# Copies within SBUF moved from GpSimd to SyncE's transfers, values read as loaded, and another order at the final layer

### Which function is being tuned?

```python
mask = q_assign[:, :, :, None] == k_assign[:, :, None, :]
scores = scale * np.matmul(q, k.transpose(0, 1, 3, 2))
scores = np.where(mask, scores, -1000000000.0)
attn = softmax(scores)                       # max, exp, sum, divide
x = attn @ v                                 # then heads side by side: [1536, 512]
...
h = np.maximum(x[mask] @ w1[e], 0.0)         # for each expert e and choice k
out[mask] += top2_w[mask, k, None] * (h @ w2[e])
...
h = np.maximum(np.maximum(x @ w1, x @ w2), x @ w3)   # the final layer, 768 wide
return h @ w_out
```

### What does the change do?

GpSimd's two doublings a head become two transfers of 192 KB each from SBUF to SBUF, issued by SyncE; the copy of the values goes, and TensorE reads them where they were loaded, so a head's values are loaded only when the head before it in that buffer has been multiplied. In the last expert slot and the final layer the order of instructions changes on TensorE, ScalarE and VectorE.

```diff
@@ -195,7 +195,6 @@
         attn = ExitStack()
         qk = [sb(f"qk{h}", [P, QT, 2 * D + MARKS], at=attn) for h in range(2)]
         vals = [sb(f"vals{h}", [P, QT, D], at=attn) for h in range(2)]
-        v_rows = [sb(f"v_rows{h}", [P, QT, D], at=attn) for h in range(2)]
         qkT = [sb(f"qkT{h}", [P, S], at=attn) for h in range(2)]
 
         q_top = [sb(f"q_top{h}", [AUG, S], F32R, at=attn) for h in range(2)]
@@ -268,7 +267,6 @@
         s_hi = sem("qkT_high_parts_ready")
         s_dup = sem("qkT_high_parts_doubled")
         s_low = sem("qkT_low_parts_ready")
-        s_vsp = sem("v_rows_ready")
         s_fold = sem("fold_ready")
         s_pv = sem("outT_in_psum")
         s_outT = sem("outT_copied")
@@ -498,24 +496,41 @@
                 dst = x_pd[bass.ds(b, 1), bass.ds(hp, 1)].rearrange("b u p t n -> p (b u t) n")
                 sp.dma_start(dst, x_pair[:]).then_inc(s_xst, 16)
 
+            def double_high(h, head):
+
+                sp.wait_ge(s_hi, 2 * head + 1)
+                sp.dma_start(q_hl[h][0:D, :].bitcast(F32), q_top[h][0:D, :].bitcast(F32)).then_inc(s_dup, 16)
+                sp.wait_ge(s_hi, 2 * head + 2)
+                sp.dma_start(k_top[h][0:D, :].bitcast(F32), k_lh[h][D:P, :].bitcast(F32)).then_inc(s_dup, 16)
+
+            def second_values(u):
+
+                sp.wait_ge(s_pv, 4 * u + 2)
+                load_v(1, 2 * u + 1)
+
             def next_pair(u):
                 first = isinstance(u, int)
 
 
                 sp.wait_ge(s_mfull, HEADUSES if first else USES * u + (PROLOGUE + FIRST_USES - USES - 3))
                 load_qk(0, 2 * u + 2)
-                sp.wait_ge(s_vsp, 2 * u + 1)
-                load_v(0, 2 * u + 2)
+                double_high(1, 2 * u + 1)
+                if not first:
+                    second_values(u)
                 sp.wait_ge(s_mfull, PROLOGUE + 3 if first else USES * u + (PROLOGUE + FIRST_USES - USES + 4))
                 load_qk(1, 2 * u + 3)
                 if not first:
                     store_x(u - 1)
-                sp.wait_ge(s_vsp, 2 * u + 2)
-                load_v(1, 2 * u + 3)
-
+                double_high(0, 2 * u + 2)
+                sp.wait_ge(s_pv, 4 * u + 4)
+                load_v(0, 2 * u + 2)
+
+            double_high(0, 0)
             next_pair(0)
             with sp.Fori(1, PAIRS - 1) as u:
                 next_pair(u)
+            double_high(1, 2 * PAIRS - 1)
+            second_values(PAIRS - 1)
             store_x(PAIRS - 2)
             store_x(PAIRS - 1)
 
@@ -574,26 +589,6 @@
             pool.tensor_tensor(w_gn[:, :, 0:D], fold.unsqueeze(1).to_broadcast([P, H, D]),
                                zeros[:, 0:1].unsqueeze(2).to_broadcast([P, H, D]), ALU.add).then_inc(s_fold, 1)
 
-            def copy_v(h, head, count):
-                pool.wait_ge(s_v[h], 16 * (count + 1))
-                if not isinstance(count, int) or count:
-
-                    pool.wait_ge(s_pv, 4 * count - 2 + 2 * h + 2)
-                pool.tensor_tensor(v_rows[h][:], vals[h][:],
-                                   zeros[:, 0:QT * D].rearrange("p (t d) -> p t d", t=QT), ALU.add).then_inc(s_vsp, 1)
-                pool.wait_ge(s_vsp, head + 1)
-
-            def double_high(h, head):
-
-                zero = zeros[0:D, 0:1].to_broadcast([D, S])
-                pool.wait_ge(s_hi, 2 * head + 1)
-                pool.tensor_tensor(q_hl[h][0:D, :], q_top[h][0:D, :].bitcast(F32), zero, ALU.add).then_inc(s_dup, 1)
-                pool.wait_ge(s_dup, 2 * head + 1)
-                zero = zeros[D:P, 0:1].to_broadcast([D, S])
-                pool.wait_ge(s_hi, 2 * head + 2)
-                pool.tensor_tensor(k_top[h][0:D, :], k_lh[h][D:P, :].bitcast(F32), zero, ALU.add).then_inc(s_dup, 1)
-                pool.wait_ge(s_dup, 2 * head + 2)
-
             def add_logits(h, u):
 
                 for half in range(2):
@@ -606,23 +601,15 @@
                     pool.tensor_tensor(dst, dst, gl_head[:, half], ALU.add).then_inc(s_gladd, 1)
 
             pool.wait_ge(s_fold, 1)
-            double_high(0, 0)
-            copy_v(0, 0, 0)
-
-            def pair(u, last):
-                double_high(1, 2 * u + 1)
-                copy_v(1, 2 * u + 1, u)
-                if not isinstance(u, int) or u:
+
+            def pair(u):
+                if not isinstance(u, int):
                     add_logits(1, u - 1)
-                if not last:
-                    double_high(0, 2 * u + 2)
-                    copy_v(0, 2 * u + 2, u + 1)
                 add_logits(0, u)
 
-            pair(0, False)
-            with pool.Fori(1, PAIRS - 1) as u:
-                pair(u, False)
-            pair(PAIRS - 1, True)
+            pair(0)
+            with pool.Fori(1, PAIRS) as u:
+                pair(u)
             add_logits(1, PAIRS - 1)
 
 
@@ -731,7 +718,7 @@
             def head_ready(head, marked):
 
                 pe.wait_ge(s_hi, 2 * head + 2)
-                pe.wait_ge(s_dup, 2 * head + 2)
+                pe.wait_ge(s_dup, 32 * head + 32)
                 pe.wait_ge(s_low, 2 * head + 2)
                 pe.wait_ge(s_top, 2 * head + 2)
                 pe.wait_ge(s_mfree, marked + 1)
@@ -783,12 +770,12 @@
 
                 pe.wait_ge(s_pta, SLOTS * u + HT * (g + 1) + 1)
                 pe.wait_ge(s_ptd, SLOTS * u + HT * (g + 1) + 1)
-                pe.wait_ge(s_vsp, 2 * u + g // 2 + 1)
+                pe.wait_ge(s_v[g // 2], 16 * (u + 1))
 
                 pe.wait_ge(s_outT, 4 * u + g + 1)
                 for kt in range(QT):
                     half = kt % 2
-                    mm = pe.matmul(pv_bank[half * D:(half + 1) * D, 0:HALF], v_rows[g // 2][:, kt, :],
+                    mm = pe.matmul(pv_bank[half * D:(half + 1) * D, 0:HALF], vals[g // 2][:, kt, :],
                                    probsT[:, g % 2, kt, :], start=(kt < 2), stop=(kt >= QT - 2))
                 mm.then_inc(s_pv, 1)
 
@@ -900,12 +887,12 @@
                                           two[0][:, kc], two[1][:, kc], kc == 0, kc == KC - 1)
                     mm.then_inc(s_rowp, 1)
                 turn_next(after, loaded)
-                turn_h(i, h, 1)
                 if not after:
                     pe.wait_ge(s_lhot, 2)
                     for t in range(2):
                         mm = pe.transpose(xp_bank(0)[:, t * P:(t + 1) * P], last_hot[:, t, :], ident)
                     mm.then_inc(s_lsp, 1)
+                turn_h(i, h, 1)
                 second_layer(k, 1, lambda c: h + c // 2 + 1 + 2)
 
             def unit(i, after):
@@ -1010,7 +997,7 @@
 
                 act.wait_ge(s_mfree, turned + 1)
                 if not (isinstance(head, int) and head < 2):
-                    act.wait_ge(s_dup, 2 * head - 2)
+                    act.wait_ge(s_dup, 32 * head - 32)
                 act.activation(q_top[h][0:D, :], qkT[h][0:D, :], ACT.Copy, scale=SCALE).then_inc(s_hi, 1)
 
             def k_high(h, head):
@@ -1144,9 +1131,9 @@
                     act.copy(last_sel[:], xp_bank(0)[:, 0:RT].rearrange("p (t r) -> p t r", t=2)).then_inc(s_lsel, 1)
 
                     act.wait_ge(s_split_d, 8 * TILES + 8)
-                    for i in (0, 1):
-                        ffn_high(i, 0)
-                        ffn_high(i, 1)
+                    ffn_high(0, 0)
+                    ffn_high(0, 1)
+                    ffn_high(1, 0)
                 else:
                     rows_high(k + 1, after)
                     split_high(k + 1, 2)
@@ -1165,6 +1152,7 @@
             small(UNITS, 3 * UNITS, 10 * UNITS, 0)
 
 
+            ffn_high(1, 1)
             ffn_high(2, 0)
             ffn_high(2, 1)
             act.sem_inc(s_fc1, 2)
@@ -1450,6 +1438,8 @@
             dve.sem_inc(s_split_d, 8)
             dve.sem_inc(s_hl, 2)
             dve.sem_inc(s_yd, 1)
+            dve.sem_inc(s_fmx, 2)
+            dve.sem_inc(s_fyd, 1)
 
             def split_low(j, c):
                 dve.wait_ge(s_split_a, 8 * j + c + 1 + 8)
@@ -1513,9 +1503,9 @@
                                       hT_hi[:, 4 * half:4 * half + 4, 0:P].bitcast(F32),
                                       ALU.subtract).then_inc(s_hl, 1)
                 if last:
-                    for i in (0, 1):
-                        ffn_low(i, 0)
-                        ffn_low(i, 1)
+                    ffn_low(0, 0)
+                    ffn_low(0, 1)
+                    ffn_low(1, 0)
                 else:
                     rows_low(k + 1, after)
                     split_low(k + 1, 2)
@@ -1580,12 +1570,11 @@
                                       ALU.subtract).then_inc(s_fxl, 1)
 
             combine_first()
+            ffn_low(1, 1)
             combined_low(0)
             for i in (2, 3):
                 ffn_low(i, 0)
                 ffn_low(i, 1)
-            dve.sem_inc(s_fmx, 2)
-            dve.sem_inc(s_fyd, 1)
 
             def last_layer(g, last):
                 for gc in range(GC):
```

### What does the profiler show before the change?

One profiled execution on the slowest core, in us unless ns is written; L12 is line 12 of the kernel. 1 busy time (PEld: TensorE's weight loads), 2 busy tenths in 40 slices (PEclk: granted clock), 3 DMA queues, 4 the chain that ended last, 5 costly groups with the idle time before them and its releaser, 6 DMA issues.

```text
span 936.6 us, 17302 instructions
## 1 busy us (share of the span) xinstructions
PE 872.7 (93%) x5783; PEld 755.0 (81%) x5783; DVE 594.5 (63%) x929; ACT 485.6 (52%) x842; POOL 157.0 (17%) x162
## 2 busy tenths in 40 slices
PE   4999999999999169999999999999996999999998
PEld 3768777777776158998989989898884999999997
DVE  4887887887886848767667576676758323323321
ACT  3777777777776327647556475564645111111111
POOL 2322332232230012011020110201103011011000
PEclk9999999999999569999999999999997999999999
DMA  5112112112100469978779687796775022022000
GB/s 117 27 43 52 42 38 54 42 27 66 42 1 17 136 211 307 319 225 292 245 230 306 224 262 265 234 296 216 249 295 157 13 67 62 5 68 67 1 23 23
DMA packets 119662, 125.62 MB, mean 134 GB/s; under 512 B 45521, under 2 KB 90705, under 8 KB 119633
## 3 DMA queue, kind: packets, MB, share of 16 engines
q1 hardware_dynamic: 112944, 102.69, 35.2%
q0 software_dynamic: 6688, 22.55, 7.4%
HBM read 110.80 MB, written 14.42 MB: 134 GB/s over the span
## 4 chain that ended last, share of the span: by engine, by line
PE 83%; DVE 10%; issue 4%; DMA 1%; ACT 1%; DVEq 0%; SPq 0%; POOL 0%; ACTq 0%; POOLq 0%
PE ps L827 20%; PE ps L829 19%; PE ps L828 19%; PE ps L791 6%; PE ps L774 5%; PE ps L743 3%; PE ps L745 3%; PE ps L719 2%; PE ps L820 2%; PE ps L708 2%; DVE probsT L1328 1%; PE ps L705 1%; DVE negmax L1308 1%; DVE crank L1274 1%; DVE ffn_w_lo L1475 1%
## 5 line engine op out<-in xcount | busy, mean ns | idle before, releaser
L1456 DVE TENSOR_TENSOR w_lo<-raw,w_hi 128x1024 fp32r<-128x1024 f32 x152 | 182.7, 1223 | 72.1 <-ACT w_hi L1086 71.4
L1086 ACT CAST w_hi<-raw 128x1024 fp32r<-128x1024 f32 x152 | 156.3, 1051 | 49.8 <-PE ps L829 49.7
L827 PE MATMUL ps<-xT_hi,ffn_w_hi 128*128 128x256 f32 x432 | 123.0, 285 | 3.5 <-DVEq L1587 3.5
L828 PE MATMUL ps<-xT_lo,ffn_w_hi 128*128 128x256 f32 x432 | 122.9, 285 | 0.0
L829 PE MATMUL ps<-xT_hi,ffn_w_lo 128*128 128x256 f32 x432 | 122.9, 284 | 0.0
L1308 DVE TENSOR_REDUCE negmax<-ps 128x1 f32<-128x768 f32 x96 | 91.6, 954 | 35.0 <-PE ps L745 30.1
L827 PE MATMUL ps<-xT_hi,w_hi 128*128 128x256 f32 x384 | 109.6, 285 | 2.5 <-DVE xT_lo L1464 1.9
L828 PE MATMUL ps<-xT_lo,w_hi 128*128 128x256 f32 x384 | 109.4, 285 | 0.0
L829 PE MATMUL ps<-xT_hi,w_lo 128*128 128x256 f32 x384 | 109.3, 285 | 0.0
L827 PE MATMUL ps<-w_hi,hT_hi 128*128 128x512 f32 x248 | 98.2, 396 | 0.0
L1025 ACT ACTIVATE probs<-ps,negmax 128x768 f32<-128x768 f32 x96 | 86.7, 903 | 21.8 <-DVE negmax L1308 18.0
(11 more groups left out here) (196 smaller groups left out, 1670.3 us busy)
## 6 DMA issues: line engine op xcount, KB each, us to landing
raw<-in_moe_w SPq DMA_DIRECT2D x152, 512.0 KB, 4.6
expert_out<-y_sb POOLq DMA_DIRECT2D x12, 512.0 KB, 3.6
f_raw<-in_ffn_w SPq DMA_DIRECT2D x3, 1536.0 KB, 13.9
qk<-in_q SPq DMA_DIRECT2D x16, 192.0 KB, 2.8
qk<-in_k SPq DMA_DIRECT2D x16, 192.0 KB, 3.2
vals<-in_v SPq DMA_DIRECT2D x16, 192.0 KB, 3.3
x<-x_pair SPq DMA_DIRECT2D x8, 384.0 KB, 3.1
out<-y_sb SPq DMA_DIRECT2D x6, 512.0 KB, 2.8
```

What stands on the lines that cost most here:

```text
L827: pe.matmul(dst, a_hi, b_hi, start=first, stop=False)
L828: pe.matmul(dst, a_hi, b_lo, start=False, stop=False)
L1086: act.copy(w_part(0, c), raw[:, c, :]).then_inc(s_split_a, 1)
L1456: dve.tensor_tensor(w_part(1, c), raw[:, c, :], w_part(0, c).bitcast(F32), ALU.subtract).then_inc(s_split_d, 1)
```

### How fast was the old version?

| what | value |
| --- | --- |
| time, median of 3 | 942.58 us (942.33 to 942.74) |
| the profiled execution: its own time, its span | 938.38 us, 936.6 us |
| busy: TensorE, its weight loads | 872.7 us (93%), 755.0 us (81%) |
| busy: VectorE, ScalarE, GpSimd | 594.5 us (63%), 485.6 us (52%), 157.0 us (17%) |
| attention; routing; experts; final layer | to 305 us; to 338 us; to 710 us; to the end |
| transfers of 192 KB (q, k, v of a head), issue to landing | 2.8, 3.2 and 3.3 us, median |
| VectorE's q_hl, 15 between 20 and 290 us | 951 ns shortest, 1318 median, 1752 longest |
| VectorE's first mark of the clusters (qk, L1283), in the chain of waits | between 0.55 and 1.25 us |
| one head: ScalarE's k_lh until TensorE wants the doubled parts | two slots on, where a slot takes 2.9 us |

### What was expected?

TensorE was taken to bound the kernel between 60 and 290 us, VectorE the final layer. Terms 3 + 0.5 + 3.9 = 7.4 us off 942.6 gave 935.2 us, range 930.5 to 939.5.

### Faster or slower?

The kernel now needs 1.4% less time.

| what | before | after |
| --- | --- | --- |
| time, median of 4 | 942.46 us (940.2 to 942.74) | 928.28 us (927.29 to 929.57) |
| ratio, 95% interval | | 0.9855 (0.9838 to 0.9872) |
| profiled execution: its own time, span | 938.38 us, 936.6 us | 929.57 us, 927.7 us |
| busy: TensorE, VectorE, GpSimd | 872.7, 594.5, 157.0 us | 873.1, 575.5, 85.8 us |
| attention ends (start of z_abs) | 305.58 us | 298.78 us |

The change saves 14.2 us, 1.5%: the right way, but about twice the forecast and outside its range. The two traces are only 8.9 us apart, because the profiled execution of before was 4.1 us faster than its median.

What follows compares the result with a forecast made beforehand.

Steps and rivals of the forecast that it cites:

- the term for attention, 3 us: Attention: with GpSimd idle VectorE recovers time, seen by the path once per pair and limited by TensorE's idle time; 3 us.
- 0.6 us a head: Attention: what VectorE was expected to win back with GpSimd idle, about 0.6 us a head, some 9 us in all.
- the undisturbed marking: Attention: VectorE's marking of the clusters, said to vary between 0.55 and 1.25 us where it meets GpSimd.
- TensorE's idle time, 4.8 us: Attention, 60 to 290 us: the gain cannot exceed TensorE's idle time, some 4.8 us, 3.7 of them waiting for probsT copies.
- The start, 0.5 us: Start of the kernel: a further gain of 0.5 us, added to the 3 us for attention.
- The final layer, 3.9 us: Final layer, where VectorE is the path: moving one ffn_low half and giving signals early save 3.9 us together.
- one weight half of VectorE's (1.7 us): Final layer: one of four ffn_low halves moves behind the combination, into the wait for the transposes; about 1.7 us.
- VectorE's late signals (2.2 us): Final layer: signals freeing TensorE's banks stand behind four more ffn_low halves; giving them early saves 2.2 us.
- The way to slower: Attention: doublings queued on SyncE arrive about 1 us late at 15 heads, about 954 us; chance of slower 0.04.

### Why was the prediction wrong?

**The cause of the 14.2 us.** In the kernel before, VectorE's instructions with two SBUF operands were held, that is stretched until GpSimd's instruction had ended, when they started while GpSimd was reading SBUF for its doublings and value copies, and TensorE then had to wait for VectorE, in the first three heads and in every second one behind them. Additions of the size of GpSimd's three instructions, which nobody waits for, brought the changed kernel from 928.28 back to 942.51 us (with VectorE held even more often than in the kernel before: its q_hl took 1542 ns on average, not 1217); the two of the doublings' size alone brought it to 933.94; memsets in place of all three left it at 928.76. The reordering at the final layer is the smaller part: with it alone undone the kernel took 932.45 us, still 9.0 below the 941.43 of the kernel before that was timed beside it.

**The step that failed: the term for attention, 3 us.** The prediction let VectorE recover from GpSimd's disturbance by 0.6 us a head, let the path see that only once per pair of heads, and capped it by TensorE's idle time. The mechanism was named rightly, and so, from the fourth head on, was where it bites, once per pair; in the first three heads it bites each time. But the traces show 9.1 us of attention gained, against a second trace of the kernel before that was taken later, of an execution of 941.58 us (6.8 against the first trace, of 938.38). Three things in that term were off.

- VectorE's recovery was put at 0.6 us a head and measured at 1.23. The prediction looked at q_hl and at the marking (qk). It left out crank, VectorE's instruction that ranks the matching clusters just before they are marked. Its mean of 830 ns stood in the same list (348 in the changed kernel), and it is held by 1.26 us in exactly the heads that lose time from 98 us on; in the first three and the last it is q_hl, at 1.66 to 1.83 us. The prediction also took 0.55 us for the undisturbed marking, which is 0.26. Only the spread shows crank: of before's eleven cranks between 90 and 290 us the median is 352 ns and the longest 1609.
- The gain was capped by TensorE's idle time, 4.8 us between 60 and 290 us. The cap does not hold: from 52 us on to the last k_lh, VectorE's subtraction once a head that gives the pace, the changed kernel is 7.3 us shorter than the second trace of before (224.20 against 231.51). The lengths of overlapping products hide stalls. In that second trace of before, three transposes of probs follow three others that should have let them start at about 247.37 (247.04 and three steps of 0.11 us):

```profile
247.04 0.55 PE L774 MATMUL ps<-cst,probs 128*128 128x128 f32 x3
248.06 0.55 PE L774 MATMUL ps<-cst,probs 128*128 128x128 f32 x3 [0.47 <-DVE probsT L1328]
```

  They start 0.69 us late, and the profile books 0.47 us of idle time; by the same 0.22 us, as an estimate, a stall of under 0.2 us would not be booked at all. In the 90 us from 200 us on, before was idle for 2.0 us and lost 1.1 us in each of 2.5 pairs, 2.8 us, against the changed kernel.
- The attention of the first trace was itself 2.3 us faster than that of the second, whose execution was 0.9 us from the median. A sum from one trace was set against a median 4 us above it.

**The start, 0.5 us.** Crank is no longer held there (0.36 us against 0.78), but the gain was spent: the transfer that doubles k was issued at 13.43 us, behind fifteen loads that SyncE issues first, and landed 4.2 us later, and TensorE waited 2.09 us for it. Its first score came at 17.69 us, in the second trace of before at 17.61. The prediction did not look at what stood ahead of the first doubling in the queue.

**The final layer, 3.9 us.** The prediction moved one weight half of VectorE's (1.7 us) out of the way and let TensorE start without VectorE's late signals (2.2 us). Both parts were right in kind: from TensorE's last expert product to the first of the final layer it took 13.29 us before and 9.56 now, 3.73 us less. Of the half's 1.7 us, the combination of the experts' outputs starts 1.49 us sooner after that product. The signals' 2.2 us came only in part: between the end of VectorE's second xT_lo, the low part of the final layer's input, and the product there were 2.2 us before and 0.5 now. Another 0.5 us was not forecast: the eight transposes in between took 1.10 us at a granted clock of 1.00 and not 1.97 at 0.50. Then 0.5 to 0.8 us went back, as TensorE stayed at the lower clock (granted 0.50, 1.2 GHz) for about 5.2 us of products instead of 3.3; leaving the clock out was a miss of its own, and about 3.0 us remain. The medians of the two kernels that differ only in this order are 4.2 us apart; that they lie near the forecast 3.9 is in part luck.

**The way to slower**, a SyncE queue that delivers the doubled parts late, did not come about: after the start TensorE waited for no transfer in the changed kernel's attention, and the doublings landed in a median of 2.5 us while the data were wanted some 6 us after their parts were made.

What stays open: the traces account for 12.0 us of the 14.2. The rest lies in how far the profiled executions are from the medians (0.9 us below for before, 1.3 above for the changed kernel), and no trace says in which stage. Nor is it known why the final order is worth 3.0 us by the traces and 4.2 by the medians.

### What carries over to other kernels?

Work handed to GpSimd is not free because GpSimd is idle: look for VectorE instructions with two SBUF operands that run beside it, and compare the longest with the shortest of each, not the means. An instruction of 0.35 us that takes 1.6 in every second round, and ends just behind another engine's, is held, and what it costs is read from the pace of the loop, not from the idle time of the busiest engine. A transfer inside SBUF on SyncE's queue, or no copy at all, takes GpSimd's reading away; stand-ins that nobody waits for tell interference from waiting in one run.

### What did the runs show of the hardware that was not expected?

- Who is held is decided by 0.01 to 0.07 us. When VectorE's q_hl came 0.01 us ahead of the value copy it lost nothing; 0.07 us behind, it took 1.74 us in place of 0.95. With that, a pair of heads took 36.33 us in the kernel with the three additions that nobody waits for, against 35.66 in the kernel before, and it ended no faster (942.51 us) although it had the better final order.
- After a wait of TensorE, when the clock falls changes with the execution. In the changed kernel it was still granted in full until the transposes, which took 1.10 us, and stayed at 0.50 for 5.2 us of the final layer's products. In the kernel with memsets on GpSimd in attention, and the same instructions here, it had fallen before the transposes, which took 1.97 us, and was back after 2.9 us of products. From the last expert product to the end both came out alike, 225.4 and 225.0 us.
- Near the start TensorE's products followed each other more slowly than later, products of 384 columns at 0.32 us and then at 0.18, while the granted clock is shown as 1.00. From the changed kernel's timeline, score products with k_top, two of which stand 0.78 us apart, then 0.46:

```profile
22.36 0.67 PE L730 MATMUL ps<-k_top,q_top 80*128 80x384 f32 x1
23.14 0.52 PE L730 MATMUL ps<-k_top,q_top 80*128 80x384 f32 x1
...
32.13 0.45 PE L730 MATMUL ps<-k_top,q_top 80*128 80x384 f32 x1
32.59 0.34 PE L730 MATMUL ps<-k_top,q_top 80*128 80x384 f32 x1
```

  In the first trace of before the short distance was there from 22.6 us on, in its second and in the changed kernel only from about 31 or 32. That difference is the 2.3 us between the two traces' ends of attention: they are 2.3 us apart at the k_lh near 34 us and still at the end. The ratio of the two distances is that of the final layer's products at a granted 0.50 and 1.00 (0.21 and 0.12 us), so these may be products at the lower clock that the row does not show; no run here decides it.
